# A sparse attention and expert kernel: scores moved one place on, the first load split, one routing step in a later block

## What was changed

It has five edits.
1. In `step` of PE and of ACT the calls `ahead(k, 1)` and `ahead(k, 2)` come one place earlier each.
2. SP loads unit 0's q and k in two halves, the first batch's and the second batch's, with a semaphore qk_first for the first; PE's tile 0 waits for that, and tile 4 for the other half.
3. The five constant loads move from ACT's queue to SP's, behind the qk loads.
4. DVE's wait for the constants and the two casts move behind iteration 0. POOL's wait for the token ids moves to where they are used.
5. The gates of the early routing (`weigh(c, 1)`) move from the block behind the last round of group 26 to the end of the block behind round 2 of group 27.

```
+        qk_first = sem("qk_first")
...
-            load_units(0)
+            for t in range(2):
+                part = slice(t * (S + HALF), (t + 1) * (S + HALF))
+                sp.dma_start(qk_sb[:, 0, t, :], qk[0][:, part]).then_inc(qk_in[0] if t else qk_first, 16)
+            sp.dma_start(qk_sb[:, 1, :, :].rearrange("p t s -> p (t s)"), qk[1]).then_inc(qk_in[1], 16)
+            sp.dma_start(id_sb[:, :], ident).then_inc(consts_in, 16)
+            for a in range(2):
+                sp.dma_start(v_sb[:, a, :, :, :].rearrange("p t c d -> p (t c d)"), v[a]).then_inc(v_in[a], 16)
+            sp.dma_start(wg_sb[:, :], wg).then_inc(consts_in, 16)
+            sp.dma_start(small_sb[:, :], small).then_inc(consts_in, 16)
+            sp.dma_start(cand_sb[:, :], cand).then_inc(consts_in, 16)
+            sp.dma_start(tok_sb[:, :, :].rearrange("p n c -> p (n c)"), tokid).then_inc(tok_in, 16)
...
-                if i == 0:
+                first = isinstance(r, int) and r == 0 and a == 0
+                if first and i == 0:
+                    pe.wait_ge(qk_first, 16)
+                if i == (FULL if first else 0):
                     hold(pe, qk_in[a], 16 * (r + 1))
...
                     ahead(k, 0)
                     if k > 0 or not first:
                         values(*before(r, k))
+                    ahead(k, 1)
                     slot(r, k, 0)
                     turn(r, GROUP * k)
-                    ahead(k, 1)
+                    ahead(k, 2)
                     if k > 0 or not first:
                         turn_back(*before(r, k))
                     turn(r, GROUP * k + 1)
-                    ahead(k, 2)
                     slot(r, k, 1)
                     turn(r, GROUP * k + 2)
...
                     ahead(k, 0)
                     if k > 0 or not first:
                         take_oT(*before(r, k))
+                    ahead(k, 1)
                     exponentiate(r, GROUP * k)
                     slot(r, k, 0)
                     take_pT(r, GROUP * k)
                     exponentiate(r, GROUP * k + 1)
-                    ahead(k, 1)
+                    ahead(k, 2)
                     take_pT(r, GROUP * k + 1)
-                    ahead(k, 2)
                     exponentiate(r, GROUP * k + 2)
...
-            dve.wait_ge(consts_in, 64)
-            dve.tensor_copy(idb_sb[:, :], id_sb[:, :]).then_inc(idb_ready, 1)
-            dve.tensor_copy(lanes[:, :], lane_row)
...
                 elif (k, rnd) == (2, ROUNDS - 1):
-                    weigh(c, 1)
...
                     dve.scalar_tensor_tensor(out=row, in0=count, scalar=base_sb[low, 0:1], in1=own, op0=ALU.add,
                                              op1=ALU.mult).then_inc(early_placed, 1)
+                    weigh(c, 1)
...
             largest(0, True)
+            dve.wait_ge(consts_in, 64)
+            dve.tensor_copy(idb_sb[:, :], id_sb[:, :]).then_inc(idb_ready, 1)
+            dve.tensor_copy(lanes[:, :], lane_row)
```

More of the change, by code:

```diff
@@ L741, in _ @@
         def _(act):
-            act.dma_start(tok_sb[:, :, :].rearrange("p n c -> p (n c)"), tokid).then_inc(tok_in, 16)
-            act.dma_start(id_sb[:, :], ident).then_inc(consts_in, 16)
-            act.dma_start(small_sb[:, :], small).then_inc(consts_in, 16)
-            act.dma_start(cand_sb[:, :], cand).then_inc(consts_in, 16)
-            act.dma_start(wg_sb[:, :], wg).then_inc(consts_in, 16)
             act.sem_inc(evac, BIAS)
@@ L1292, in mask @@
                         biases(r + 1, 0)
-            pool.wait_ge(tok_in, 16)
             biases(0, 0)
@@ L1306, in _ @@
             pool.wait_ge(tiled, 1)
+            pool.wait_ge(tok_in, 16)
             pool.tensor_tensor(token_marks[:, :, NTA:2 * NTA], at_tile[:, :, :],
```

## The program it belongs to

```
scores = (q @ k.T) / sqrt(D)
kth = partition(scores, -32)[..., -32]            # 32nd largest of each row
attn = softmax(where(scores >= kth, scores, -1e9))
x = concat_heads(attn @ v)                        # [4, 576, 512]
logits = x @ w_gate
for s in range(S):
    fresh = argmax(logits[b, s])
    e = fresh if s == 0 or sigmoid(x[b, s] @ w_local) < 0.5 else prev_e
    p = softmax(logits[b, s])
    out[b, s] = p[e] * (relu(x[b, s] @ w1[e]) @ w2[e])
```

## The kernel as it stood

| | us |
|---|---|
| median of 3 timed runs | 1017.45 |
| lowest and highest of them | 1014.45 and 1017.72 |
| profiled execution, its own time | 1011.88 |
| its span, first to last instruction | 1010.0 |
| PE busy | 791.0 (78%) |
| DVE busy | 762.0 (75%) |
| POOL busy | 613.7 (61%) |
| ACT busy | 419.4 (42%) |
| mean granted clock of PE | 0.849 |

### Profiler output for the unedited kernel

How to read it: one execution, slowest core, us unless ns; L and a number is a source line. 1 busy time by engine, 2 the same in 40 slices (tenths; PEclk the granted TensorE clock), 3 DMA queues, 4 the chain that set the end, 5 groups by cost and what they waited for, 6 DMA issues and landing times.

```text
span 1010.0 us, 16010 instructions
## 1 busy us (share of the span) xinstructions
PE 791.0 (78%) x3938; PEld 445.9 (44%) x3939; DVE 762.0 (75%) x1624; ACT 419.4 (42%) x914; POOL 613.7 (61%) x557
## 2 busy tenths in 40 slices
PE   2566666766766766567998889878888999999996
PEld 1343433434433443354554545545454444444442
DVE  5999999999999999899999999999944111111110
ACT  2445555544545555434565565656540111111111
POOL 0878887787878788568888888888812111101111
PEclk7667686676667577657999999999989999999998
DMA  3081001010101104010146145254135155454500
GB/s 122 1 352 65 20 31 49 2 48 13 36 13 35 48 0 142 1 48 22 60 178 235 55 183 219 81 205 184 57 146 188 51 190 208 189 195 162 232 22 27
DMA packets 17498, 103.98 MB, mean 103 GB/s; under 512 B 2638, under 2 KB 5198, under 8 KB 13328
## 3 DMA queue, kind: packets, MB, share of 16 engines
q1 hardware_dynamic: 10560, 57.68, 15.3%
q10 hardware_dynamic: 3024, 34.21, 8.6%
q0 software_dynamic: 3840, 11.28, 3.2%
HBM read 93.72 MB, written 10.75 MB: 103 GB/s over the span
## 4 chain that ended last, share of the span: by engine, by line
DVE 35%; PE 29%; issue 27%; POOL 3%; ACT 2%; DVEq 2%; DMA 1%; ACTq 0%; POOLq 0%
DVE top L978 19%; DVE work L986 13%; PE ps L681 10%; PE ps L686 10%; POOL p_sb L1277 2%; DVEq L200 2%; PE ps L522 1%; PE ps L403 1%; PE ps L670 1%; PE ps L432 1%; PE ps L514 1%; DMA wg_sb<-in_wg 1%; POOL p_sb L1280 1%; PE ps L662 1%; ACT p_sb L767 1%
## 5 line engine op out<-in xcount | busy, mean ns | idle before, releaser
L1277 POOL TENSOR_SCALAR p_sb<-s_sb,top 128x576 f32<-128x576 f32 x141 | 314.5, 2231 | 92.4 <-DVE top L978 89.2
L978 DVE MAX8 top<-work 128x8 f32<-128x576 f32 x432 | 302.4, 775 | 0.0
L403 PE MATMUL ps<-id_sb,p_sb 128*128 128x128 f32 x720 | 134.6, 331 | 184.6 <-ACT p_sb L767 184.6
L1280 POOL TENSOR_TENSOR p_sb<-p_sb,s_sb 128x576 f32<-128x576 f32 x141 | 198.6, 1409 | 26.2 <-POOL p_sb L1277 25.4
L986 DVE MATCH_REPLACE8 work<-top,work 128x576 f32<-128x576 f32 x288 | 213.8, 773 | 0.0
L403 PEld LDWEIGHTS ps<-id_sb,p_sb 128*128 128x128 f32 x720 | 99.0, 169 | 231.5 <-issue 231.5
L1174 DVE TENSOR_SCALAR moe<-ps 128x512 f32<-128x512 f32 x30 | 20.8, 692 | 193.3 <-PE ps L681 193.3
L393 PE MATMUL ps<-qk_sb 64*128 64x288 f32 (+1 forms) x640 | 140.5, 578 | 6.8 <-DMA qk_sb<-in_qk 5.9
L775 ACT ACTIVATE pT_sb<-ps 128x640 f32<-128x640 f32 x144 | 101.4, 704 | 104.7 <-PE ps L403 102.2
L767 ACT ACTIVATE p_sb<-p_sb,nmax 128x576 f32<-128x576 f32 x144 | 110.9, 770 | 79.4 <-POOL p_sb L1280 78.5
L432 PE MATMUL ps<-pT_sb,v_sb 128*64 128x64 f32 (+5 forms) x1152 | 123.5, 378 | 8.7 <-ACT pT_sb L775 8.7
(11 more groups left out here) (155 smaller groups left out, 678.2 us busy)
## 6 DMA issues: line engine op xcount, KB each, us to landing
w_sb<-in_w SPq DMA_DIRECT2D x16, 2048.0 KB, 12.6
w_sb<-in_w ACTq DMA_DIRECT2D x16, 2048.0 KB, 10.6
qk_sb<-in_qk SPq DMA_DIRECT2D x16, 864.0 KB, 4.6
v_sb<-in_v SPq DMA_DIRECT2D x16, 320.0 KB, 2.9
x_dram<-x_sb SPq DMA_DIRECT2D x2, 1024.0 KB, 5.8
x_dram<-x_sb SPq DMA_DIRECT2D x2, 768.0 KB, 4.6
x_dram<-x_sb SPq DMA_DIRECT2D x2, 256.0 KB, 2.4
wg_sb<-in_wg ACTq DMA_DIRECT2D x1, 292.0 KB, 8.1
```

Source lines behind the costliest of these rows:

```text
L403: mm = pe.transpose(ps[:, bank + c // 4, (c % 4) * P:(c % 4 + 1) * P], p_at(n % GROUP)[:, c * P:(c + 1) * P], id_sb[:, :])
L978: dve.max(top[:, par, j, rnd, :], src).then_inc(chain, 1)
L1277: pool.tensor_scalar(p_at(j)[:, 0:S], s_at(n % RING), top[:, k % 2, j, ROUNDS - 1, 7:8], -BIG, ALU.is_lt, ALU.mult).then_inc(masked, 1)
L1280: pool.tensor_tensor(p_at(j)[:, 0:S], p_at(j)[:, 0:S], s_at(n % RING), ALU.add).then_inc(added, 1)
```

## A guess before measuring

DVE was taken to pace the attention stage and PE the expert tail. Start 3.8, gates 3.8 and score order 0.8 summed to 8.4 us: 1003.5 for the profiled execution, forecast 1009, range 1003 to 1015 (own range 1006 to 1012).

## Timing with the edit

The edit saved 0.8% of the run time.

The changed kernel takes 1006.91 us (median of 5 runs, 1005.97 to 1009.49), the kernel before, measured beside it, 1016.0 us (5 runs, 1011.64 to 1017.72). The ratio is 0.992, 95% interval 0.9891 to 0.9949: 9.1 us between the medians. The forecast was 1009 and 8.4 us. The profiled execution took 1006.36 us, its span is 1004.5.

The account below looks back on a forecast made before the run.

Parts of the forecast that it names:

- The start: DVE's first groups: constants' wait gone, first scores earlier, casts now on the path; net 3.8 us (2.4 to 4.5).
- The wait on constants: DVE's first round: only score copies hold the first three MAX8s, so it ends at 10.93, not 13.61: 2.7 us.
- The halves: First load: a half takes 3.6 us and lands at 4.5 instead of 5.87, moving PE, ACT and MAX8 by 1.4 us.
- Rival 1: First load: halves bring nothing, so the start wins 2.4 instead of 3.8 us; 1010.4 us, chance 0.15.
- The gates: Early routing, group 26: DVE's wait for ACT's exponential goes when four steps move later; 3.8 us (3.0 to 3.8).
- rival 4: Group 27's block waits for base_ps, so the gates' 3.8 us are lost; 1013 us, taken into the 5% left over.
- The order: Scores one place on: copies come up to 4.5 us earlier, DVE's two short waits vanish; 0.8 us (0 to 0.8).
- The four loop gaps: DVE idle where its loop branches back (187, 276, 556, 645 us), not waits on data; 6.2 us counted as staying.
- All moves as a block: Last group and tail: everything behind the routing follows DVE's clock, except that 0.48 us may be eaten.
- rival 2: Last loop: PE and ACT set the pace, four groups give back 5.6 us; gain 2.8, 1014.7 us, chance 0.12.
- Rival 3: POOL, ACT, PE ring closes: later exponential costs 1.4 us in each of 17 groups, 24 us; 1033 us, chance 0.06.
- The level: Profiled execution of 1011.88 us stood 5.6 below the three runs' median of 1017.45; same amount off the median gives 1009.05.

Follow-up runs that it names:

- the whole load: The changed kernel with unit 0's q and k loaded in one piece again, still first on SP's queue: 1008.84 us, ratio 0.9927.
- two pairs: Changed kernel with new against old order of scores: 1006.91 and 1010.55 us; the same with DVE's loops written out: 1000.0 and 1001.66 us.
- padding of 1.98 us: The changed kernel with 16 small ACT copies ahead of the first exponential of every group: 1061.29 us, ratio 1.0436.

## Afterwards

### Why the prediction was right

The sum was 8.4 us; DVE's last group moved by 8.83 and the medians by 9.1. By the ratio it is 0.8%, 8.1 us, with an interval of 5 to 11. But the profiled spans moved by only 5.5, and the prediction said 1003.5 for the profiled execution, which took 1006.36. That the medians give nearly the sum is in part luck: DVE won what was forecast, the end kept less of it, and the execution of before that the terms were read from was quicker than its median.

- **The start, 3.8.** Measured 4.03 at group 6. The wait on constants: 2.7 predicted, 2.8 measured (lead of 2.80 at group 1 with the whole load). The halves: 1.4 predicted, 1.5 measured. The casts 0.3, measured 0.26. The first MATCH_REPLACE8 came at 9.23, forecast 9.6. Rival 1 (halves bring nothing) is refuted by the whole load's later start. I took 3.6 us for a half; the median from issue to landing is 3.3. The Trainium skill, "DMA: Bandwidth & Descriptors" (Anatomy of one DMA), gave an estimate of 3.0; the measurement lies between the two. That section measured its figures on loads that GpSimd issues, and this one is SP's, which the prediction left out. The ten loads on one queue went out over 5.55 us (0.75 to 6.30), not 3.6, and cost nothing all the same: the last but one, the candidates, held PE's tile 6 to 12.28, and DVE needed it only at 36.11.
- **The gates, 3.8.** Measured 3.94 from group 26 to 29. Nothing waited for base_ps, so rival 4 did not come.
- **The order, 0.8.** Both waits went, and as a term against the profiled execution 0.8 is right. The margin is smaller than "up to 4.5 us": the third copy now ends 5.3 us ahead of DVE in quiet groups, where it ended some 2.4 ahead, but at group 46 only 0.77 for 0.15. The step "both waits vanish: 0.8 us (0 to 0.8)" failed as the price of edit 1: it counted the waits that the kernel before had, and not those that it would have as soon as DVE came earlier. Against the other edits it is worth 5.3 us at DVE's last group (1.3 of it a larger gap at the loop end in the first of two pairs) and 2.6 us of the time by the ratios in both pairs (1.7 and 3.6 by the medians), clear of noise only just in the second. The sum came out all the same, because it also took for granted that start and gates keep their 7.6 us up to the end. Without edit 1 they kept 3.6 of it at DVE and 5.1 to 5.5 of the time.
- **The four loop gaps, counted as staying.** They stay, 6.43 us for 6.17. That they aren't waits on data was right, and they are nearly as large as what edits 2 to 5 win at DVE's group 29, 8.0 us.
- **"All moves as a block."** Not quite. The prediction allowed 0.48 us to be eaten at the end; it was 0.71 at lmax and 0.7 more at the first matmul of the tail. ACT's exp of tile 15 moved by 7.28, from 734.60 to 727.32, with its data from DVE there 1.65 us before:

```profile
724.91 0.76 DVE L1100 TENSOR_TENSOR p_sb<-p_sb,s_sb 128x576 f32<-128x576 f32 x1
...
725.38 1.30 PE L417 MATMUL ps<-id_sb,p_sb 128*128 128x128 f32 x5 [1.64 <-ACT p_sb L776]
...
726.72 0.70 ACT L784 ACTIVATE pT_sb<-ps 128x640 f32<-128x640 f32 x1 [0.79 <-PE ps L417]
...
727.32 0.77 ACT L776 ACTIVATE p_sb<-p_sb,nmax 128x576 f32<-128x576 f32 x1
```

  PE's turn and ACT's copy of it now come last, which is rival 2's mechanism, in the last group alone and for 1.5 us, not in four groups for 5.6.
- **Rival 3, the ring.** It doesn't close here, as said. POOL's 0.95 us of wait for DVE was a weak argument, though: one more copy and one more score ahead close it, for 22.7 us at DVE's last group, some 3 of it in a longer loop gap.
- **The level.** Luck had a part here too. Setting the sum against the profiled execution and adding back its 5.6 us under the median gave 1009.05, 2.1 above what was measured.

### What to carry to other kernels

An edit that gives slack to a producer may be worth not the waits of today but those that other edits' gains would meet; take it out of the whole, not only put it in alone. Where the bounding engine has a gap of one to two microseconds once per loop iteration, at its first instruction, with a different releaser each time, look for an instruction packet some 2 us ahead of that instruction, and write that engine's loop out first: here that was worth 6.9 us for no change in the work. Moving work earlier on an engine in a ring has an edge that the quiet part of a profile doesn't show: one place further than this change costs 25 us.

### What was unexpected of the hardware

- DVE's gap behind a backward branch is 1.4 to 1.9 us where the DMA engines are under 0.1 busy and 3.3 to 4.8 us where the branch meets loads that keep them 0.30 busy or more. The packet with the next instructions then starts later, and DVE's first instruction follows it by 2.2 us either way. A start 1.5 us later thus cost 3.7 us at the last group.
- Where the slack is short, a fall of PE's clock goes with its loss. A score at the lower level takes 1.33 us in place of 0.76, and padding of 1.98 us in a group whose copy was 5.3 us early cost 2.5 us in each, with the granted clock going from 0.73 to 0.59.
